# Attention and two MLPs on one core: the means' third copy, one query transpose, one centring and two loads change places

### What is the reference?

```python
def attn(q, k, v):                      # 2 x 8 heads x 768 x 64
    k_sum = k.reshape(B, H, 24, 32, D).max(axis=3)      # block maxima of the keys
    v_sum = v.reshape(B, H, 24, 32, D).mean(axis=3)     # block means of the values
    local = where(abs(i - j) < 16, q @ k.T / sqrt(D), -1e9)
    coarse = q @ k_sum.T / sqrt(D) + log(32)
    a = softmax(concatenate([local, coarse]))
    return a @ concatenate([v, v_sum])

def mlp1(x):                            # 1536 x 512, inner width 1536
    xn = x / sqrt(mean(x * x) + 1e-6) * rms_g
    return (silu(xn @ w_gate) * (xn @ w_val)) @ w_out

def mlp2(x):                            # inner width 2048
    h = x @ w_in
    return (h - tanh(h)) @ w_out
```

### What does the change do?

Five edits, all in the work on batch 0's attention. The means go into the third buffer by a VectorE copy of the first buffer's rows, in place of a third write by ScalarE. The transposes of query tile 3 go behind the probability transposes of tile 1. On GpSimd, `centre(5, 0)` goes ahead of `inverse_rms(3)`; on ScalarE, `exp(5, 0)` goes ahead of `split_x(1)`. On the load queue, the values of tile 5 and weight tile 1 go ahead of all four key loads of batch 1; they stood behind the first two.

```diff
@@ -256,7 +256,7 @@
         k_T, q_T, k_copied, q_copied, k_maxed = sem("k_T"), sem("q_T"), sem("k_copied"), sem("q_copied"), sem("k_maxed")
         key_window, kmax_spread, v_paired = sem("key_window"), sem("kmax_spread"), sem("v_paired")
         k1_T, q1_T, k1_copied, q1_copied = sem("k1_T"), sem("q1_T"), sem("k1_copied"), sem("q1_copied")
-        means_mm, means_act = sem("means_mm"), sem("means_act")
+        means_mm, means_act, means_dve = sem("means_mm"), sem("means_act"), sem("means_dve")
         scored, shifted, centred, probs = sem("scored"), sem("shifted"), sem("centred"), sem("probs")
         probs_T, probsT_copied, pv_done = sem("probs_T"), sem("probsT_copied"), sem("pv_done")
         den_plus, den_inv, o_copied = sem("den_plus"), sem("den_inv"), sem("o_copied")
@@ -514,11 +514,10 @@
             load_q(5)
             load_values(3)
             load_values(4)
+            load_values(5)
+            load_xy(1)
             sp.wait_ge(k_arranged, PAIRS)
             for c in range(PAIRS):
-                if c == 2:
-                    load_values(5)
-                    load_xy(1)
                 sp.dma_start(k_rows[:, 2 * c:2 * c + 2, :], k_p[1][:, 2 * c:2 * c + 2, :]).then_inc(k_in[c], 16)
             load_q(TPB)
             sp.wait_ge(means_mm, 1)
@@ -659,9 +658,9 @@
             move_windows(1)
             spread_maxima(0)
             for T in range(TPB):
+                centre(T, 0)
                 if T == TPB - 1:
                     inverse_rms(T - 2)
-                centre(T, 0)
                 centre(T, 1)
                 if 2 <= T < TPB - 1:
                     inverse_rms(T - 2)
@@ -855,7 +854,9 @@
                 if par == 0:
                     pe.wait_ge(landed, count)
                     pe.wait_ge(ones_done, 2)
-                    pe.wait_ge(means_act, min(T + 1, 3) if T < TPB else 5)
+                    pe.wait_ge(means_act, min(T + 1, 2) if T < TPB else 4)
+                    if 2 <= T < TPB:
+                        pe.wait_ge(means_dve, 1)
                     if T:
                         pe.wait_ge(o_copied, T)
                 elif T == TPB:
@@ -874,7 +875,7 @@
                 if T:
                     pe.wait_ge(xT_lo_done, T)
                 else:
-                    pe.wait_ge(means_act, 3)
+                    pe.wait_ge(means_act, 2)
                 for c in range(KC):
                     last = nc.tensor.transpose(TX[:, c * P:(c + 1) * P], xn[T % 2][:, c * P:(c + 1) * P], ident[:])
                 last.then_inc(xT_done, 1)
@@ -1136,13 +1137,15 @@
             for T in range(TPB):
                 if 3 <= T + 1 < TPB:
                     scores(T + 1)
-                if 3 <= T + 2 < TPB:
+                if 4 <= T + 2 < TPB:
                     transpose_q(T + 2)
                 if T == TPB - 1:
                     gate(0, 0, 0)
                 if T:
                     transpose_probs(T, 0)
                     transpose_probs(T, 1)
+                if T == 1:
+                    transpose_q(T + 2)
                 if T >= 2:
                     transpose_x(T - 2)
                 weigh_values(T, 0)
@@ -1499,16 +1502,14 @@
             for T in range(1, TPB):
                 if T >= 3:
                     xT_high(T - 3)
+                exp(T, 0)
                 if T == TPB - 1:
                     split_x(1)
-                exp(T, 0)
                 exp(T, 1)
                 if T == 1:
                     means(vw_early[:, 1], TX).then_inc(means_act, 1)
                 copy_probs(T, 0)
                 copy_probs(T, 1)
-                if T == 1:
-                    means(vw_early[:, 2], TX).then_inc(means_act, 1)
                 if T + 2 < TPB:
                     copy_q(T + 2)
                 square(T - 1)
@@ -1686,6 +1687,11 @@
                         accum_out=mx[:, u % 4, c:c + 1])
                 row.then_inc(shifted, 1)
 
+            def repeat_means():
+                dve.wait_ge(means_act, 1)
+                nc.vector.tensor_copy(vw_early[WIN:KEYS, 2, :, :, 0:D],
+                                      vw_early[WIN:KEYS, 0, :, :, 0:D]).then_inc(means_dve, 1)
+
             def normalise(T):
                 dve.wait_ge(pv_done, 2 * T + 2)
                 o = out_banks(T)[:, :, 0:PAIRS * DV].rearrange("p b (c d) -> p b c d", c=PAIRS)
@@ -1997,6 +2003,8 @@
                 if 3 <= T < TPB - 1:
                     xT_low(T - 3)
                 normalise(T - 1)
+                if T == 1:
+                    repeat_means()
                 if T == TPB - 1:
                     arrange_k(1, 0)
                 if T >= 2:
```

### What did one profiled run look like?

The page is one execution under the profiler, slowest core; times in us unless marked ns, Lnnn a source line. Parts: engine busy times, 40 slices in busy tenths (PEclk is TensorE's granted clock), DMA queues, the critical chain, the costliest instruction groups (busy, mean ns, idle before and its releaser), DMA issues.

```text
span 620.6 us, 10869 instructions
## 1 busy us (share of the span) xinstructions
PE 609.2 (98%) x3990; PEld 568.8 (92%) x3990; DVE 420.0 (68%) x843; ACT 323.5 (52%) x622; POOL 171.1 (28%) x223
## 2 busy tenths in 40 slices
PE   7989999999999999999999999999999999999997
PEld 7679999999999998888888899999999989888886
DVE  4688766665643659877776789998544497666643
ACT  5686554445423436555555577766333275555542
POOL 4765421211110322222220745561200222222200
PEclk9999999999999999999999999999999999999999
DMA  9999831332211303222221332224123032222102
GB/s 258 187 240 218 155 83 44 95 95 44 77 53 51 94 1 101 70 69 68 69 69 34 122 118 69 68 68 126 46 76 94 0 100 72 68 69 69 34 2 101
DMA packets 96187, 53.91 MB, mean 87 GB/s; under 512 B 33736, under 2 KB 90312, under 8 KB 95944
## 3 DMA queue, kind: packets, MB, share of 16 engines
q1 hardware_dynamic: 95704, 52.44, 32.4%
q10 hardware_dynamic: 432, 0.79, 0.3%
HBM read 50.07 MB, written 3.15 MB: 86 GB/s over the span
## 4 chain that ended last, share of the span: by engine, by line
PE 92%; ACT 2%; DVE 2%; DMA 1%; POOL 1%; issue 1%; SPq 0%; DVEq 0%; POOLq 0%
PE bank L883 11%; PE bank L885 11%; PE bank L884 11%; PE bank L940 11%; PE bank L942 10%; PE bank L944 10%; PE bank L1049 7%; PE bank L1048 7%; PE bank L1047 7%; PE bank L847 2%; PE bank L867 2%; PE bank L817 1%; PE bank L753 1%; DMA k_rows<-in_k_dram 1%; PE bank L879 1%
## 5 line engine op out<-in xcount | busy, mean ns | idle before, releaser
L1718 DVE TENSOR_TENSOR h_lo<-pd,h_hi 128x384 fp32r<-128x384 f32 x112 | 71.0, 635 | 29.0 <-ACT h_hi L1442 14.0
L1049 PE MATMUL bank<-y_hi,h_lo 128*128 128x512 f32 x192 | 75.5, 393 | 0.0
L1048 PE MATMUL bank<-y_lo,h_hi 128*128 128x512 f32 x192 | 75.4, 393 | 0.0
L1047 PE MATMUL bank<-y_hi,h_hi 128*128 128x512 f32 x192 | 75.3, 392 | 0.0
L706 POOL TENSOR_TENSOR ws_raw<-x_raw 128x256 f32<-128x256 f32 x16 | 12.0, 751 | 209.1 <-PE bank L944 127.6
L883 PE MATMUL bank<-h_hi,z_hi 128*128 128x384 f32 x192 | 64.9, 338 | 0.0
L885 PE MATMUL bank<-h_hi,z_lo 128*128 128x384 f32 x192 | 64.5, 336 | 0.0
L884 PE MATMUL bank<-h_lo,z_hi 128*128 128x384 f32 x192 | 64.5, 336 | 0.0
L1309 ACT CAST h_hi<-pd 128x384 fp32r<-128x384 f32 x48 | 24.7, 515 | 48.5 <-DVE pd L1748 36.5
L1426 ACT COPY part<-bank 128x384 f32<-128x384 f32 x48 | 23.0, 478 | 43.4 <-PE bank L944 42.2
L1049 PEld LDWEIGHTS bank<-y_hi,h_lo 128*128 128x128 f32 x192 | 36.0, 188 | 8.2
(11 more groups left out here) (207 smaller groups left out, 1707.7 us busy)
## 6 DMA issues: line engine op xcount, KB each, us to landing
x_raw<-in_moe_w_in_dram SPq DMA_DIRECT2D x32, 256.0 KB, 3.4
y_raw<-in_moe_w_out_dram SPq DMA_DIRECT2D x32, 256.0 KB, 2.8
x_raw<-in_moe_w_gate_dram SPq DMA_DIRECT2D x24, 256.0 KB, 3.2
y_raw<-in_moe_w_val_dram SPq DMA_DIRECT2D x24, 256.0 KB, 3.3
z_raw<-in_moe_w_out_dram SPq DMA_DIRECT2D x16, 384.0 KB, 3.4
k_rows<-in_k_dram SPq DMA_DIRECT2D x8, 384.0 KB, 5.7
qn<-in_q_dram SPq DMA_DIRECT2D x12, 256.0 KB, 6.4
vw_early<-in_v_dram SPq DMA_DIRECT2D x12, 192.0 KB, 6.3
```

Of the source, the lines that this page charges most:

```text
L1047: nc.tensor.matmul(AB[t][:], a_hi, w_hi, start=begins, stop=False, skip_group_check=True)
L1048: nc.tensor.matmul(AB[t][:], a_hi, w_lo, start=False, stop=False, skip_group_check=True)
L1049: last = nc.tensor.matmul(AB[t][:], a_lo, w_hi, start=False, stop=ends, skip_group_check=True)
L1718: nc.vector.tensor_tensor(dst, full, high.bitcast(f32), ALU.subtract).then_inc(done, 1)
```

### What were the times without the change?

| what | before |
|---|---|
| median of 3 runs | 623.07 us (622.44 to 624.69) |
| the profiled execution's own time | 622.46 us |
| its span in the trace | 620.6 us |
| TensorE busy (PE) | 609.2 us, 98% |
| VectorE busy (DVE) | 420.0 us, 68% |
| ScalarE busy (ACT) | 323.5 us, 52% |
| GpSimd busy (POOL) | 171.1 us, 28% |
| granted TensorE clock | 0.999 of full speed |

### What was expected?

The prediction took batch 0's attention in the first 50 us, a chain across engines, as the bound. A gain of 1.1 us less 0.1 or 0.2 takes about 0.9 to 1.0 off 623.07: 622.1 us, range 621.0 to 623.2.

### Did it help?

The kernel needs nearly the same time, 0.16% less.

| what | before | after |
|---|---|---|
| median of 17 runs each, taken together | 623.07 us (622.03 to 624.69) | 621.91 us (621.26 to 623.08) |
| ratio after to before | | 0.9984, 95% interval 0.9978 to 0.9991 |
| span of the profiled execution | 620.6 us | 619.8 us |

The account below looks back on a forecast made before the run.

Parts of the forecast that it names:

- That the gain reaches the end: Head, first 50 us: TensorE is hardly idle from the first gate product, so the head's gain should reach the end whole.
- The size: Copy of query tile 3 on ScalarE starts about 1.0 us sooner, scores of tile 3 on TensorE about 1.1 us sooner.
- the transposes of tile 3 that stand later: TensorE, 0.6 us behind the probability transposes: cost nothing and let the probability copies start some 0.1 us sooner.
- The copy on VectorE: Means copy, about 1 us by estimate, falls into VectorE's 1.37 us of idle time before the normalisation of tile 1.
- The centring and the exponentials: Earlier half centring gives nothing for TensorE, because the gate product already covers those probabilities.
- The loads: First k_rows load issued at 38.3 us, landing near 44.2; VectorE wants it at 44.0, slack 0.2; 0 to 0.3 us lost.

### Why was the prediction right?

**The outcome and its cause.** Predicted were 622.1 us and a gain of about 0.9 to 1.0 us; measured were 621.91 us and 1.0 us by the ratio. The cause is the write of the block means that left ScalarE. It stood directly between the probability copies of tile 1 and the copy of query tile 3, for which TensorE waited. With the means copied on VectorE alone, and none of the other edits, the kernel took 621.70 us on 622.76 (ratio 0.9983), and TensorE's stretch from the scores of tile 2 to those of tile 3 fell from 6.35 to 5.23 us (5.22 with all edits). With all edits but this one it took 622.64 on 623.11 (0.9996).

**That the gain reaches the end.** The step was that everything behind the scores of tile 3 follows the same data and that TensorE is hardly idle behind the first gate product, so that the gain arrives whole. In the medians it held, and nearly everywhere in the chain: the stretch of 14.96 us from these scores to the first gate product is the same to 0.01 us in ten of the twelve traces of the experiments, the exceptions being the one where the clock fell and the one in which VectorE's normalisation was moved as well. From the gather of the block sums to the end it is 547.9 to 548.2 us wherever the gather keeps its place. Between the two lies a stretch that can take something back: in the one trace of the changed kernel it took 0.54 us (below).

**The size.** The copy of query tile 3 was to start 1.0 us sooner and the scores 1.1; the stretch shrank by 1.13. With the third write done twice it grew by 1.05. Part of the 1.1 had been credited to the transposes of tile 3 that stand later (0.1 us). Alone they give 0.16 us, but not on top: with the means write gone, the stretch is 5.23 us without them and 5.22 with them. With the write gone the scores no longer wait for ScalarE but stand behind TensorE's own product with the values of tile 1, which starts 4.1 us behind the scores of tile 2 in every one of these traces; what ScalarE wins beyond that is not used. The sum was right, this attribution was not.

**The copy on VectorE.** The step was that it costs nothing, being shorter than 1.37 us of idle time. It took 0.69 us, less than the 1 us estimated from ScalarE's write, and left 0.61 us idle.

**The centring and the exponentials.** Their exchange was predicted to give nothing, as a gate product covers them. With it alone the kernel took 622.73 us on 622.79.

**The loads.** This is the term that was mis-sized. The prediction added up the issue times of the kernel before (38.3 us for the first key load) and the landing time, and charged 0 to 0.3 us for VectorE's wait. The load was issued at 35.55 us: the weight load's issue took 0.80 us in place of 1.85 and the next 0.51 in place of 2.02. The issue of the six value loads ahead of them took 8.75 us, where four and two of them had taken 5.22 and 2.04, and it began 1.63 us sooner (25.37 for 27.00), which is not the change's doing. With the moved loads as the only edit the first key load was issued at 36.17 us. So the issue times of this queue did not move along with their instructions, and could not be added up. VectorE never waited for a key load; the moved loads alone gave 622.67 us on 623.11, and the changed kernel with them put back 621.88 on 622.76. The term is 0. That the forecast of 1.1 less 0.1 or 0.2 meets the 1.0 us of the ratio so closely is luck, as the interval reaches from 0.6 to 1.4 us.

**What the prediction did not have.** A wait it did not name appears in the trace of the changed kernel: the gather of the block sums waited 0.43 us for GpSimd and lengthened its stretch by 0.54 us. The sums depend on a load that does not come sooner when the chain does. GpSimd's adds on it began between 53.0 and 57.2 us in traces with the same bytes ahead of it, and the wait comes when they begin later than about 13.6 us behind the first gate product (25.4 less 11.8). With that load 512 KB later, the adds began at 58.89 us and TensorE waited 2.3 us. In the medians of the timed runs no cost of it can be told: the version with the gather a gate product later, out of this wait's reach, measured 0.9984, like the changed kernel. So the 0.1 us that lie between the chain's 1.13 us and the 1.0 us of the ratio are not explained by it, and are inside the interval.

### What carries over to other kernels?

In a head that is one chain across engines, look for an operation that stands ahead of a copy on which TensorE waits, though nobody needs its result yet, and give it to an engine that is idle there. Its length is won (1.12 us here for a write of 1.02), but only up to the next thing that the waiting engine needs, which can be its own work; a second edit that shortens the same wait then adds nothing. Before the gain is booked, list what is tied to the load queue and not to the chain: each such wait has a slack that the gain uses up. Don't add up the issue times of a busy load queue as if they were work.

### What did the runs show of the hardware?

- A wait of 2.11 us on TensorE in the head left the granted clock at 1.00 in one execution and brought it to 0.50 in another of the same program, where the following 32 small matmuls took 1.88 instead of 1.05 us. With waits of 1.06 us or less at that place no trace showed a fall. Nine of the ten executions of that program have mean granted clocks of 0.994 to 0.997, one of 81 of the kernel before has. A microsecond added to this chain cost 2.4 to 3.1 us in the medians, while the microsecond taken away gave 1.0.
- Beside GpSimd's adds VectorE's operations that read SBUF alone were often slower (0.55 to 1.34 us, 0.75 to 1.77 us; a third kind took 1.26 and 0.56 us beside adds in the same trace), and one that reads a bank was not (0.68 us). A load that lands early is therefore not free either.
- The start of GpSimd's adds, for which GpSimd waits for a load behind many others in the queue, scatters over 4 us between executions of programs that have the same bytes ahead of it.
